# Reordering loads, roundings and low parts around the seam between two fused layers

## What was changed

On the load queue w_sg's four blocks come in front of w_in's v half (wiv). ScalarE rounds the first part of x2 ahead of the last gates, and rounds w_in's u half (wiu) behind the Gelu of v tile 3 instead of between the keys. The low part of wiu moves from VectorE to GpSimd, behind the power of tile 3. Three of w_sg's seven low parts move on VectorE from in front of the v tiles to behind tiles 3, 4 and 5. The roundings of the normalised values between the u tiles are spread a little differently.

```diff
-        POOL_LOWS = [("wr", 0, 0), ("wk", 0, 0), ("wk", 0, 1)]
+        POOL_LOWS = [("wr", 0, 0), ("wk", 0, 0), ("wk", 0, 1), ("wiu", 0, 0)]
...
-        DVE_LOWS += [("wv", n, 0) for n in range(4)] + [("wiv", 0, 0), ("wiu", 0, 0), ("wout", 0, 0)]
+        DVE_LOWS += [("wv", n, 0) for n in range(4)] + [("wiv", 0, 0), ("wout", 0, 0)]
...
             attention_over(sp)
-            for j in parts_of("wiv"):
-                load_part(sp, j)
             for name in ("A21", "A22", "A11", "A12"):
                 i, j = int(name[1]) - 1, int(name[2]) - 1
                 sp.dma_start(wsg_raw[name][:], wsgT.rearrange("(t p) s -> p t s", p=P)[
                     :, j * THIRD:(j + 1) * THIRD, i * HALF:(i + 1) * HALF]).then_inc(s_wsg, 16)
-            for j in parts_of("wiu"):
+            for j in (*parts_of("wiv"), *parts_of("wiu")):
                 load_part(sp, j)
...
             for n in range(B * ST):
                 power(n)
+                if n == KT:
+                    for j in parts_of("wiu"):
+                        low_part(pool, j, wl_done)
...
                 else:
+                    split_x2(0)
                     gate(s, *RS[0])
                     gate(s, *RS[1])
...
                         high_weight(j)
                     key_high(s, 1)
-                    split_x2(0)
                     key_high(s, 2)
-                    for j in parts_of("wiu"):
-                        high_weight(j)
                     key_high(s, 3)
...
                 if n < KT:
                     split_x2(2, n)
+                elif n == KT:
+                    for j in parts_of("wiu"):
+                        high_weight(j)
...
                 if n:
-                    at = 2 * (n - 1) if n <= 7 else n + 6
-                    for x_, q in parts[at:at + (2 if n <= 7 else 1)]:
+                    many = 2 if n <= 7 or n in (10, 11) else 1
+                    for x_, q in parts[:many]:
                         high_part(x_, q)
+                    del parts[:many]
...
                     split_x2(0)
-                    for j in parts_of("wiu"):
-                        low_part(dve, j, wl2_done)
                     for name in WSG_HIGHS[:4]:
                         wsg_low(dve, name)
                     for tile in VS:
                         value(s, *tile)
                     split_x2(1)
-                    for name in WSG_HIGHS[4:]:
-                        wsg_low(dve, name)
...
                 if n < KT:
                     split_x2(2, n)
+                elif n < KT + len(WSG_HIGHS) - 4:
+                    wsg_low(dve, WSG_HIGHS[4 + n - KT])
```

## The computation

```python
def _moe2_ref(x, w_in, g_ln, w_sg, b_sg, w_out):
    h = gelu(x @ w_in)                       # tanh form
    u, v = h[..., :d_ff // 2], h[..., d_ff // 2:]
    v_n = (v - mean(v)) / sqrt(var(v) + 1e-06) * g_ln
    v_s = einsum('ts,bsd->btd', w_sg, v_n) + b_sg[None, :, None]
    return x + (u * v_s) @ w_out
```

## Where the time went without the edit

| what | before |
|---|---|
| time, median of 3 runs | 310.38 us (309.69 to 310.93) |
| profiled execution's own time | 310.98 us |
| its span in the trace | 309.3 us |
| TensorE (PE) busy | 297.6 us, 96% |
| VectorE (DVE) busy | 245.3 us, 79% |
| ScalarE (ACT) busy | 166.8 us, 54% |
| GpSimd (POOL) busy | 94.7 us, 31% |
| PE busy from 190 to 200 us | 5.64 of 10 us, granted clock 0.92 |
| PE busy from 200 to 280 us | 80 of 80 us |

### One profiled run, no edit

How to read it: one execution, slowest core, us unless ns; L and a number is a source line. 1 busy time by engine, 2 the same in 40 slices (tenths; PEclk the granted TensorE clock), 3 DMA queues, 4 the chain that set the end, 5 groups by cost and what they waited for, 6 DMA issues and landing times.

```text
span 309.3 us, 7446 instructions
## 1 busy us (share of the span) xinstructions
PE 297.6 (96%) x2872; PEld 279.4 (90%) x2872; DVE 245.3 (79%) x417; ACT 166.8 (54%) x342; POOL 94.7 (31%) x89
## 2 busy tenths in 40 slices
PE   8999999999999999999999799499999999999996
PEld 3689899999999999999999798289999999999995
DVE  5989999996999889795365999977983889987222
ACT  7479986816774677277569975233774332412000
POOL 7440440136068046305303401443000144455000
PEclk9999999999999999999999999899999999999999
DMA  7999109002800910320095007000000033400222
GB/s 245 397 409 393 44 22 381 8 8 57 363 10 9 342 70 8 125 91 6 12 350 210 2 1 305 0 2 0 1 2 1 0 104 110 198 0 25 104 79 100
DMA packets 12794, 35.54 MB, mean 115 GB/s; under 512 B 1296, under 2 KB 7632, under 8 KB 11216
## 3 DMA queue, kind: packets, MB, share of 16 engines
q1 hardware_dynamic: 12336, 34.56, 30.0%
q10 hardware_dynamic: 416, 0.45, 0.4%
HBM read 29.79 MB, written 4.72 MB: 112 GB/s over the span
## 4 chain that ended last, share of the span: by engine, by line
PE 82%; DVE 9%; ACT 5%; issue 3%; ACTq 0%; DVEq 0%
PE dense L1073 29%; PE dense L465 5%; PE dense L466 5%; PE dense L467 5%; PE ps L465 3%; PE ps L467 3%; PE ps L466 3%; PE dense L1157 3%; PE dense L461 3%; PE ps L912 2%; PE puy L467 2%; PE puy L465 2%; PE puy L466 2%; PE puy L1022 2%; PE puy L998 2%
## 5 line engine op out<-in xcount | busy, mean ns | idle before, releaser
L823 POOL TENSOR_TENSOR k_l<-sq,k_h 128x512 fp32r<-128x512 f32 x22 | 31.0, 1418 | 32.8 <-ACT sq L1487 30.3
L1073 PE MATMUL dense<-xkr_h,wk_h 128*128 128x256 f32 x144 | 38.5, 289 | 0.0
L1073 PE MATMUL dense<-xkr_h,wk_l 128*128 128x256 f32 x144 | 36.0, 283 | 0.0
L868 POOL TENSOR_TENSOR gated_l<-gu,gated_h 128x384 fp32r<-128x384 f32 x16 | 20.0, 1258 | 50.0 <-ACT gated_h L1618 50.0
L1073 PE MATMUL dense<-k_h,wv_h 128*128 128x256 f32 x120 | 32.1, 292 | 2.0 <-ACT k_h L1475 2.0
L1073 PE MATMUL dense<-k_h,wv_l 128*128 128x256 f32 x120 | 30.9, 282 | 0.0
L1073 PE MATMUL dense<-xkr_l,wk_h 128*128 128x256 f32 x144 | 30.3, 283 | 0.0
L1073 PEld LDWEIGHTS dense<-xkr_h,wk_h 128*128 128x128 f32 x144 | 27.5, 191 | 0.3
L1073 PEld LDWEIGHTS dense<-xkr_h,wk_l 128*128 128x128 f32 x144 | 26.7, 192 | 0.0
L1618 ACT CAST gated_h<-gu 128x384 fp32r<-128x384 f32 x16 | 8.2, 514 | 33.5 <-DVE gu L2111 33.5
L1435 ACT ACTIVATE xf<-X,par 128x256 f32<-128x256 f32 x36 | 17.5, 504 | 16.0 <-DMA X<-y 14.9
(11 more groups left out here) (291 smaller groups left out, 930.4 us busy)
## 6 DMA issues: line engine op xcount, KB each, us to landing
inw<-in_units SPq DMA_DIRECT2D x6, 1154.5 KB, 6.8
vb<-in_vT SPq DMA_DIRECT2D x12, 384.0 KB, 7.8
inw<-in_units SPq DMA_DIRECT2D x4, 1026.5 KB, 8.9
x_aside<-x SPq DMA_DIRECT2D x1, 2304.0 KB, 6.9
x<-x_aside SPq DMA_DIRECT2D x1, 2304.0 KB, 8.5
out_y<-y_out SPq DMA_DIRECT2D x12, 192.0 KB, 1.9
wsg_rawA<-in_wsgT SPq DMA_DIRECT2D x3, 576.0 KB, 9.1
wk_raw<-in_moe_w_k SPq DMA_DIRECT2D x3, 512.0 KB, 10.5
```

Source lines behind the costliest of these rows:

```text
L823: pool.tensor_tensor(k2_l[:, 2 * n:2 * n + 2], sq[:, j % 2].rearrange("p (g t) -> p g t", g=2), k2_h[:, 2 * n:2 * n + 2], ALU.subtract).th ...
L868: pool.tensor_tensor(gated_l[b, x][:, cols], gu[b, x][:, cols], gated_h[b, x][:, cols], ALU.subtract).then_inc(gl_done, 1)
L1073: return pe.matmul(pm[bk][:, n * T:(n + 1) * T], weight[:, t, cols], inputs[:, t], start=first, stop=last, skip_group_check=True)
```

## On the chip

New time over old: 0.9758, so faster.

The kernel after takes 302.66 us (median of 4 runs, 302.18 to 303.02); the kernel before, in the same comparison, 310.03 us (309.55 to 310.93). The ratio is 0.9758, 95% interval 0.9729 to 0.9787: 7.4 us less. The two profiled executions are further apart, 310.98 and 302.18 us, with spans of 309.3 and 300.5 us, because the profiled execution of before is slower than each of the four timed ones and the profiled one of after is the fastest of its four.

A forecast was written before the change was run, and what follows sets the result against it. TensorE was taken to set the end from the last stage of the first half on. 310.4 - 6.2 (waits) - 1.3 (clock) + 0.5 (GpSimd) = 303.4 us, range 301.4 to 306.6.

The forecast's parts named there:

- The main cause: TensorE's 4.4 us wait for the last low part of batch 1's x2: nearly all removed by shortening VectorE's row.
- The keys: TensorE's 2.0 us wait for the last rounded keys: keys come some 3 us earlier, so the wait vanishes.
- the end of VectorE's row: Last low part of batch 1's x2 ends near 191.4 instead of 198.0 us; TensorE asks near 191.
- The load order: w_sg landing in front starts VectorE about 1 us earlier; w_in's first half lands at about 165.5 us.
- The clock: TensorE below full clock around the 4.4 us wait: with the wait under 1 us, about 1.3 us returns.
- the low part of w_in's second half: On GpSimd it needs perhaps 4 us, holding back the powers and so VectorE: 0.5 us of cost.
- The move of w_in's second half: Takes a 1.46 us cast from between ScalarE's keys and 1.74 us out of VectorE's row.
- 6.2 us of waits: Gain from TensorE's two waits, 2.0 us for keys and 4.4 us for x2's low part: some 6.2 of 6.4 us.

## Looking back

### Why the prediction was right

The forecast was 303.4 us with a range of 301.4 to 306.6; 302.66 us was measured, against 310.03 before.

**The main cause.** VectorE worked without a pause from the landing of w_sg to the last low part of batch 1's x2, and TensorE stood still 4.4 us for that part. Moving three low parts of w_sg (3.9 us of VectorE) behind it did most of the work. Alone in the kernel before, that move took the time from 310.56 to 306.06 us; taken back out of the kernel after, it brought the wait back at 2.7 us and the time to 306.81 (4.1 us more in the medians, 3.4 by the ratios to the kernel before). With all of the change, the part is there at 190.1 us, TensorE asks for it at 191.0, and no wait is left in this stretch.

**The keys.** The forecast counted the 2.0 us wait for the last rounded keys as gone, because the casts between the keys would leave. It went: the last keys are rounded 3.4 us earlier. But alone it was no gain. With only the rounding of x2 moved ahead of the gates the keys' wait fell to 0.2 us and the kernel took 311.43 us against 310.56, since TensorE stood 0.8 us for GpSimd's low part of the keys, then 5.1 us instead of 4.4 at the later wait, with the clock down for longer. The forecast had this in its form: it set the end of VectorE's row (191.4 us) against the moment at which TensorE, by then 2 us early, would ask (191), and so it could count both waits. No run shows the keys' 2.0 us by themselves with VectorE's row already short; that they are a gain there rests on the trace of the kernel after, where both waits are gone.

**The load order.** The forecast let w_sg's early landing start VectorE about 1 us sooner and put w_in's first half at about 165.5 us. VectorE started 2.5 us sooner (163.07 against 165.59 us), and w_in's first half held nothing up: ScalarE rounded it at 165.60 us without waiting. This term was mis-sized, too small by 1.5 us. With the old load order put back, the wait for x2's low part was 1.1 us and the time 304.01 us, so a little over 1 us of the gain belongs here. The rest of the 2.5 us is the margin of 0.9 us, and 0.5 us by which TensorE itself asked later with the old order.

**The clock.** The forecast worked out 0.9 us for the stretch behind the wait and about as much in front of it, some 1.8 us together, but counted only 1.3, without a reason for the difference. The nine matmuls behind the long wait took 3.73 us before (198.09 to 201.82 us) and 2.06 us after (190.97 to 193.03 us): 1.7 us. So the working was right and the term too small by 0.4 us. Rows of TensorE's timeline in the kernel before:

```profile
198.46 0.63 PE L466 MATMUL dense<-wiv_l,x_h 128*128 128x512 f32 x1
198.89 0.63 PE L467 MATMUL dense<-wiv_h,x_l 128*128 128x512 f32 x1
...
201.82 0.39 PE L465 MATMUL dense<-wiv_h,x_h 128*128 128x512 f32 x1
202.05 0.39 PE L466 MATMUL dense<-wiv_l,x_h 128*128 128x512 f32 x1
```

Matmuls of 512 columns started 0.43 us apart behind the long wait and 0.23 us apart otherwise: the clock was at 1.2 GHz for about nine of them (granted clock 0.57 from 198 to 202 us), then at 2.4. The Trainium skill, "TensorE: Matmul & The Clock Gate", Part 1, names these two levels and gives 426.7 and 215.7 ns between starts at 512 columns; the trace agrees with the first, and shows some 6% more than the second.

**GpSimd.** The forecast held 0.5 us for the low part of w_in's second half there. It took 4.27 us (about 4 was assumed) and held back a normalisation, but no wait of TensorE came of it, and a kernel without it, with the whole handling of that half as before, took 303.35 us, ratio 0.9764 against 0.9758. So this term was zero, as far as these runs resolve. The move of w_in's second half, which the forecast counted with 1.74 us in VectorE's row, gained almost nothing: with it undone TensorE missed only 0.3 us, since the other moves had already used up the wait.

**The sum.** The forecast had 6.2 us of waits and 1.3 of clock, less 0.5 for GpSimd: 7.0 us. In the profiles the waits gave 6.4 us, the clock 1.7, GpSimd cost nothing and small gaps gave 0.7: 8.8 us. The medians differ by 7.4. The mechanism was right, but that the sum lies only 0.4 us from the medians is partly luck: the three errors all point the same way, and what hides them is that the profiled execution of before was 0.95 us slower than the median of its kernel and that of after 0.48 us faster. Which of its pieces the other executions were faster in was not seen, as only one of each kernel has a trace here.

### What to carry to other kernels

Two waits of the bottleneck can lie one behind the other, and the second can end at a time that another engine sets by its own unbroken row of work. Then taking the first away gains nothing until that row is shorter (here 2.0 us of wait, and the kernel took 0.3% longer). So don't add the waits up: compare the time at which the last input is ready with the time at which it is asked for. In such a row, look for work whose reader comes much later (here the low parts of w_sg) and put it behind the work that is asked for first; the load that the row begins with goes first on the queue. Stop when the ready time has passed the asking time: here the move of w_in's second half, on top of the others, bought hardly more than margin.

### What the runs showed of the hardware that was not expected

**The clock falls in one execution and not in the next.** Behind waits of about the same length TensorE's granted clock fell or held. It held through the keys' wait of 2.0 us in the kernel before (1.00 from 170 to 180 us), and fell behind the same wait of 2.0 us in the kernel with only w_sg's low parts moved (0.83). In the kernel with those low parts put back the wait was 2.7 us in the trace, and three runs of four had a mean clock of 0.993 or 0.994 (306.57 to 307.28 us), the fourth 1.0 (305.16 us). Behind 1.1 us it held. The kernel before varies too: eleven of its thirteen runs had 0.993 or 0.994, the other two 0.987 (311.34 us) and 0.983 (311.96 us), and these were its slowest. What decides it is not shown. In the one kernel the run with the full clock was 1.4 to 2.1 us faster than the others, in the kernel with only the low parts moved 0.2 to 0.8 us; both are as large as the gain of some parts of this change.

**A normalisation on VectorE took as long as GpSimd's subtraction let it.** The timelines of the kernel after, first VectorE, then GpSimd (start, duration):

```profile
191.47 1.35 DVE L594 TENSOR_TENSOR wsg_lS<-wsg_rawS,wsg_hS 128x1152 fp32r<-128x1152 f32 x1
192.74 0.69 DVE L2117 BATCH_NORM_STATS2 stats<-gv 128x6 f32<-128x512 f32 x1
...
193.75 2.74 DVE L2063 TENSOR_SCALAR vn<-gv,mv,rstd 128x512 f32<-128x512 f32 x1
...
198.68 0.54 DVE L2063 TENSOR_SCALAR vn<-gv,mv,rstd 128x512 f32<-128x512 f32 x1
```

```profile
191.94 4.27 POOL L515 TENSOR_TENSOR wiu_l<-wiu_raw,wiu_h 128x1536 fp32r<-128x1536 f32 x1
...
196.17 0.73 POOL L860 TENSOR_TENSOR rstd<-vare,half_neg 128x1 f32<-128x1 f32 x1
```

The normalisation that ordinarily takes 0.54 us took 2.74 and ended at 196.5 us, just behind GpSimd's subtraction (196.2); bn_stats at 192.74, inside the same subtraction, kept its 0.69 us. One normalisation was held up so in each of the three kernels measured that have this subtraction on GpSimd (2.74, 2.74 and 3.23 us). With the subtraction back on VectorE all took 0.54 us. The Trainium skill, "SBUF — State Buffer", Who interferes with whom, says that a tensor_scalar on VectorE can enter a mode in which it takes a port pair that GpSimd also uses, that whoever comes first keeps it for the whole instruction, and that an operation with at most one SBUF input outside the two-port modes is not touched. The trace agrees on both instructions, though it doesn't show the mode.

It went the other way as well: GpSimd's subtraction began inside a VectorE subtraction with two inputs (191.47 us, 1.35 us) and took 4.27 us. In the kernel with w_sg's low parts put back, where no such subtraction was under way on VectorE when it began, it took 3.50 us.

While the normalisation was held up, ScalarE waited 4.33 us for a free buffer, where 1.7 to 2.1 us were usual around it; TensorE, with eight banks, did not notice. Taking a subtraction off VectorE and giving it to GpSimd thus still cost VectorE 2.2 us, more than the 1.74 us that it had taken there, only at a moment when VectorE was not what TensorE waited for.
